# Scores and the w_in-by-attention products taken in fp32 from the loaded tiles, a first weight unit in two steps, and casts moved to the end of a quad

## The diff under test

The scores of both batches and all pieces are computed with one fp32 matmul each on the loaded tiles in place of three fp32r matmuls on split parts; the splitting of q, k, w_in and the attention matrix is gone, and each w_in chunk of batch 0 has its own buffer (batch 1: three in turn). The squares of a group are written to a tile of their own. VectorE alone adds the squares of batch 0. Batch 1's score groups start one pair later. The first weight unit is cast in two parts, and the high casts of weight units and the small steps of batch 1's softmax move to the end of a quad in ScalarE's and VectorE's streams.

```diff
             def group0(g):                                   # TensorE
-                s, rs = g % 2, g % QK_SLOTS
+                rs, count = g % QK_SLOTS, group_tiles(g)[1]
                 pe.wait_ge(qk_loaded[rs], g // QK_SLOTS * 32 + 32)
                 for m in range(CK):
-                    for t in ((0, 1) if g == 0 else (G - 1,)):
-                        ins = nc.tensor.matmul(X[:, m, 0:C], qk_raw[:, rs, 1, t, m * P:(m + 1) * P],
...
-                    pe.wait_ge(qk_lo_done, g)
-                    ins = scores([qk_parts[:, s, a] for a in range(2)], G - 1, lambda m: X[:, m, 0:C], False)
+                    if g == GROUPS - 1 and m == CK - 1:
+                        norms0()
+                    for t in range(count):
+                        ins = scores(qk_raw[:, rs], t, m, X[:, m, 0:C], g == t == 0,
+                                     g == GROUPS - 1 and t == count - 1)
                 ins.then_inc(s_done, 1)
...
+            def scores(raw, t, m, out, first, last):
+                return nc.tensor.matmul(out, raw[:, 1, t, m * P:(m + 1) * P], raw[:, 0, t, :], start=first, stop=last,
+                                        skip_group_check=True)
...                                                           # piece
-                    x = [tuple(src[:, a, c, :] for a in range(2)) for c in range(CK)]
-                    w = [tuple(a_t[b][:, a, c, m * P:(m + 1) * P] for a in range(2)) for c in range(CK)]
-                    ins = products(piece_bank(b, n)[:, m * 2 * P:(m + 1) * 2 * P], w, x, m == 0, True)
+                    for c in range(CK):
+                        ins = nc.tensor.matmul(piece_bank(b, n)[:, m * 2 * P:(m + 1) * 2 * P],
+                                               a_t[b][:, c, m * P:(m + 1) * P], src[:, c, :], start=m == c == 0,
+                                               stop=c == CK - 1, skip_group_check=True)
...
-        GROUP_QUADS = [(0, n) for n in (4, 5, 6)] + [(1, n) for n in (0, 1, 2, 4, 5, 6)]
-        GROUP_QUADS += [(i, n) for i in (2, 3, 4) for n in (1, 2, 4, 5, 6)]
+        GROUP_QUADS = [(i, n) for i in (1, 2, 3, 4) for n in (1, 2, 3, 4, 5, 6)]
...                                                           # after batch 0's scores, TensorE
             transposes(0)
-            for n in range(4):
+            pe.wait_ge(x_lo_done, 1)
+            nc.tensor.matmul(banks(0)[2], xp[:, 0, HI, 0:P], xp[:, 0, HI, :], start=True, stop=True, ...)
+            for n in range(3):
                 piece(0, n)
-            pe.wait_ge(x_lo_done, 1)
-            wait_unit(pe, 0)
-            nc.tensor.matmul(banks(0)[2], w7[:, 0, HI, 0, :], xp[:, 0, HI, :], start=True, stop=True, ...)
             m1(quads[0])
             m5(quads[0])
+            piece(0, 3)
...                                                           # ScalarE, after batch 0's scores
             x_hi(0, 0)
+            x_hi(0, 1)
             A.activation(warm[:, :], ones[:, 0:1], ACT.Exp)
-            for n in range(4):
-                win_hi(n)
+            x_hi(0, 2)
+            wo_hi(0, "A", 0)
+            x_hi(0, 3)
+            wo_hi(0, "A", 1)
             exps(0)
-            x_hi(0, 1)
-            x_hi(0, 2)
-            a_t_hi(0)
-            for n in range(4, 8):
-                win_hi(n)
+            copy_at(0)
+            x_hi(0, 4)
+            x_hi(0, 5)
+            x_hi(0, 6)
             evac_piece(0, 0)
-            for c in (3, 4, 5):
-                x_hi(0, c)
-            hi7(0, "A", 0)
+            first_hi(0)
+            first_hi(1)
             evac_piece(0, 1)
...
+            def first_hi(part):
+                a, z = ((0, 3), (3, 7))[part]
+                if part == 0:
+                    act.wait_ge(piece_evac, 2)
                 else:
-                    act.wait_ge(piece_done, 8)
...
+                    act.wait_ge(first_t_made, 4)
+                A.activation(w7[:, 0, HI, a:z, :], w7_raw[:, 0, 1 + a:1 + z, :], ACT.Copy).then_inc(w7_hi_done, 1)
...                                                           # gated_quad, ScalarE (hidden_quad likewise)
-                for n in units_at(Q):
-                    hi7(*n)
-                second_batch(Q)
                 if nxt and Q.q == Q.nq - 1:
                     x_hi(Q.g + 1, 4)
                 hi_p1(Q)
...
                 if after is not None:
                     keep_m5(after)
+                for n in units_at(Q):
+                    hi7(*n)
+                second_batch(Q)
                 for n in wo_units_at(Q):
                     wo_hi(*n)
...                                                           # group0, VectorE
-                    V.tensor_copy(qk_parts[:, s, HI, 0, :, :], qk_raw[:, rs, 0, 0:G - 1, :]).then_inc(q_hi_done, 1)
...
-                tot = sq_acc0[:, 0, 0:2, :]
-                V.tensor_tensor(tot, tot, qk_sq[:, s, 0, 0:2, :], ALU.add).then_inc(q_acc_done, 1)
...
-                    for x in range(2):
-                        ins = V.tensor_tensor(qk_parts[:, s, LO, x, :, :], qk_raw[:, rs, x, 0:G - 1, :],
-                                              qk_parts[:, s, HI, x, :, :].bitcast(F32), ALU.subtract)
-                    ins.then_inc(qk_lo_done, 1)
+                tot = sq_acc0[:, :, 0:count, :]
+                V.tensor_tensor(tot, tot, qk_sq[:, g % 2, :, 0:count, :], ALU.add).then_inc(acc_done, 1)
```

More of the change, by code:

```diff
@@ L122, in attention_moe_kernel @@
         qk_raw = at("qk_raw", [P, QK_SLOTS, 2, G, C], F32, W7)
[L123 to L126, removed]
+        qk_sq = at("qk_sq", [P, 2, 2, G, C], F32, W7 + 24576)
+        win_at = [WORK + 2048 * n for n in range(4)] + [OUT + 2048 * n for n in range(3)] + [XP + 10 * 2 * ROW]
+        win0 = [at(f"win0_{n}", [P, CK, 2 * P], F32, win_at[n]) for n in range(FH // 2)]
         ATT = W7 + 8 * UNIT7
         qk1_raw = at("qk1_raw", [P, 2, 2, G1, C], F32, ATT)
-        qk1_parts = at("qk1_parts", [P, 2, 2, 2, G1, C], F32R, ATT + 8192)
+        qk1_sq = at("qk1_sq", [P, 2, 2, G1, C], F32, ATT + 8192)
+        a_t0 = at("a_t0", [P, CK, C], F32, ATT + 16384)
+        sq_acc0 = at("sq_acc0", [P, 2, G, C], F32, ATT + 18432)
         sq_acc1 = at("sq_acc1", [P, 2, G1, C], F32, ATT + 24576)
[L132 to L139, removed]
+        a_t1 = at("a_t1", [P, CK, C], F32, WO)
+        win1 = [at(f"win1_{n}", [P, CK, 2 * P], F32, WO + 2048 * (n + 1)) for n in range(3)]
         a_t = (a_t0, a_t1)
@@ L151, in attention_moe_kernel @@
         qk1_loaded = [sem(f"qk1_loaded{s}") for s in range(2)]
-        win_loaded = [sem(f"win_loaded{s}") for s in range(2)]
-        win1_loaded = sem("win1_loaded")
+        win0_loaded = [sem(f"win0_loaded{n}") for n in range(8)]
+        win1_loaded = [sem(f"win1_loaded{s}") for s in range(3)]
         w7_loaded = [sem(f"w7_loaded{s}") for s in range(2)]
@@ L160, in attention_moe_kernel @@
         sq_done = sem("sq_done")
[L161 to L165, removed]
+        acc_cleared = sem("acc_cleared")
+        acc_done = sem("acc_done")
         s_done = sem("s_done")
@@ L246, in wait_unit @@
             if u == 0:
[L247 removed]
+                engine.wait_ge(first_lo_done, 2)
             else:
@@ L414, in load_qk1 @@
                 if g >= 2:
-                    sp.wait_ge(qk1_acc_done, 4 * g)
+                    sp.wait_ge(qk1_sq_done, g - 1)
+                    sp.wait_ge(s1_done, g - 1)
                 for x in range(2):
@@ L427, in _ @@
             load_raw(0)
-            load_win(0)
-            load_win(1)
+            for n in range(3):
+                load_win0(n)
             load_wo(0, "A", 0)
             load_wo(0, "A", 1)
-            load_win(2)
-            load_win(3)
+            for n in range(3, FH // 2):
+                load_win0(n)
             load_qk1(0)
@@ L471, in _ @@
             pool.memset(sq_acc1[:, :, :, :], 0.0).then_inc(qk1_acc_done, 4)
[L473 to L492, removed]
             def combine7(b, ph, n):
@@ L538, in group_acc @@
                         tot = sq_acc1[:, x, t, :]
-                        pool.tensor_tensor(tot, tot, qk1_raw[:, g % 2, x, t, :], ALU.add)\
+                        pool.tensor_tensor(tot, tot, qk1_sq[:, g % 2, x, t, :], ALU.add)\
                             .then_inc(qk1_acc_done, 2 // group_count(g))
[L542 to L545, removed]
             wo_lo(0, "A", 0)
@@ L561, in _ @@
                     group_acc(g)
-                g = group_at(Q)
-                if g is not None:
-                    group_lo(g)
         @block.tensor
         def _(pe):
[L569 to L575, removed]
+            def scores(raw, t, m, out, first, last):
+                return nc.tensor.matmul(out, raw[:, 1, t, m * P:(m + 1) * P], raw[:, 0, t, :], start=first, stop=last,
+                                        skip_group_check=True)
@@ new lines, in group0, with norms0 @@
+                    for t in range(count):
+                        ins = scores(qk_raw[:, rs], t, m, X[:, m, 0:C], g == t == 0,
```

(135 more changed lines are left out.)

128 lines of the change are left out of this document (27 added, 101 removed).

## The program it belongs to

```python
# q, k, v: (2, 6016, 256) fp32; w_in (256, 2048); w_gate, w_val (256, 1536)
qn = q / (norm(q, axis=1) + 1e-6)
kn = k / (norm(k, axis=1) + 1e-6)
s = kn.transpose(0, 2, 1) @ qn / tau        # 256 x 256 per batch, summed over 6016 rows
s = s - s.max(-1, keepdims=True)
a = exp(s); a /= a.sum(-1, keepdims=True) + 1e-9
x = v @ a                                   # 12032 tokens of 256
h = x @ w_in                                # expert one, 2048 wide
x = (h - tanh(h)) @ w_out
y = (sigmoid(x @ w_gate) * (x @ w_val)) @ w2_out   # expert two, 1536 wide
```

## The kernel as it stood

| what | value |
|---|---|
| time, median of 3 | 2293.11 us |
| the profiled execution | 2291.04 us, span 2289.2 us |
| busy TensorE / VectorE / ScalarE / GpSimd | 2209.1 / 1482.4 / 1348.6 / 461.0 us |
| mean granted TensorE clock | 0.983 of full speed |
| TensorE busy, granted clock, 20 to 60 us (scores of batch 0) | 24.26 of 40 us, 0.99 |
| DMA share and rate, 20 to 60 us | 0.58, 195 GB/s |
| start of the cast of one score group to that two groups later | 33.27 to 41.93 us |
| TensorE busy, 60-80, 80-100, 100-120 us | 16.93, 9.78, 14.90 of 20 us; clock 0.80, 0.67, 0.68 |
| TensorE busy, 160-180, 180-200 us | 16.86, 15.71 of 20 us; clock 0.94, 0.89 |
| TensorE busy, 200 to 600 us | 400 of 400 us, clock 1.00 |
| TensorE busy, 1150-1170, 1220-1240 us | 15.14, 17.57 of 20 us; clock 0.94, 0.86 |
| TensorE busy, 1170-1220 us, by 10 us | 8.12, 9.45, 7.57, 7.54, 7.50; clock 0.95, 0.83, 0.83, 1.00, 0.94 |
| TensorE busy, 1240 to 1300 us | 60 of 60 us, clock 1.00 |

### Profiler output for the unedited kernel

One profiled execution on the slowest core, in us unless ns is written; L12 is line 12 of the kernel. 1 busy time (PEld: TensorE's weight loads), 2 busy tenths in 40 slices (PEclk: granted clock), 3 DMA queues, 4 the chain that ended last, 5 costly groups with the idle time before them and its releaser, 6 DMA issues.

```text
span 2289.2 us, 28470 instructions
## 1 busy us (share of the span) xinstructions
PE 2209.1 (96%) x9847; PEld 1827.6 (80%) x9847; DVE 1482.4 (65%) x2190; ACT 1348.6 (59%) x2256; POOL 461.0 (20%) x597
## 2 busy tenths in 40 slices
PE   5698999999999999999988999999999999999999
PEld 4587888888878888888867888888887888888887
DVE  8665677666766666666544777767776666566654
ACT  4466666666665564555545666666676555455454
POOL 6555433333362000000045100000036100000000
PEclk9799999999999999999999999999999999999999
DMA  5311111120220110100111011011022011010000
GB/s 188 121 36 64 38 64 46 51 68 15 79 72 5 37 36 2 37 10 28 46 33 55 14 37 37 0 37 37 1 82 73 1 37 37 1 37 35 2 19 18
DMA packets 55711, 93.63 MB, mean 41 GB/s; under 512 B 4368, under 2 KB 38416, under 8 KB 55568
## 3 DMA queue, kind: packets, MB, share of 16 engines
q1 hardware_dynamic: 55568, 91.82, 12.0%
HBM read 67.14 MB, written 24.66 MB: 40 GB/s over the span
## 4 chain that ended last, share of the span: by engine, by line
PE 91%; DVE 2%; ACT 2%; issue 2%; POOL 2%; DMA 1%; SPq 0%; ACTq 0%; DVEq 0%
PE ring L351 51%; PE acc L351 39%; DVE qk_parts L1160 1%; DVE qk_parts L1148 1%; POOL w L514 0%; POOL win_parts L486 0%; POOL wo L522 0%; ACT ring L927 0%; DMA raw<-v_t 0%; ACT gp L1005 0%; DMA qk_raw<-k 0%; POOL qk_parts L529 0%; ACT work L970 0%; DMA win_raw<-w_in 0%; ACT w L870 0%
## 5 line engine op out<-in xcount | busy, mean ns | idle before, releaser
L351 PE MATMUL ring<-xp,w 128*128 128x502 f32 x5040 | 1304.0, 393 | 26.2 <-ACT ring L927 25.7
L351 PEld LDWEIGHTS ring<-xp,w 128*128 128x128 f32 x5040 | 954.7, 190 | 230.0 <-ACT ring L927 29.7
L351 PE MATMUL acc<-gp,wo 128*128 128x502 f32 x4032 | 1059.5, 392 | 7.9 <-DVE gp L1319 7.6
L351 PEld LDWEIGHTS acc<-gp,wo 128*128 128x128 f32 x4032 | 765.9, 190 | 172.1 <-DVE gp L1319 12.4
L1273 DVE TENSOR_TENSOR work<-ring,work 128x502 f32<-128x502 f32 x240 | 163.3, 681 | 269.7 <-PE ring L351 266.1
L1319 DVE TENSOR_TENSOR gp<-work,gp 128x502 fp32r<-128x502 f32 x240 | 181.1, 754 | 137.8 <-ACT gp L1005 130.1
L1005 ACT ACTIVATE gp<-work 128x502 fp32r<-128x502 f32 x144 | 89.9, 624 | 301.1 <-DVE work L1299 301.1
L1265 DVE TENSOR_TENSOR ring<-ring,work 128x502 f32<-128x502 f32 x240 | 165.1, 688 | 155.7 <-PE ring L351 144.7
L1324 DVE TENSOR_TENSOR gp<-work,gp 128x502 fp32r<-128x502 f32 x240 | 163.7, 682 | 103.1 <-ACT gp L1013 103.1
L933 ACT ACTIVATE work<-ring 128x502 f32<-128x502 f32 x240 | 141.0, 588 | 75.3 <-PE ring L351 69.5
L927 ACT ACTIVATE ring<-ring 128x502 f32<-128x502 f32 x240 | 137.5, 573 | 21.1 <-PE ring L351 1.5
(11 more groups left out here) (112 smaller groups left out, 1825.8 us busy)
## 6 DMA issues: line engine op xcount, KB each, us to landing
raw<-v_t SPq DMA_DIRECT2D x24, 502.0 KB, 5.1
x_kept<-out_sb SPq DMA_DIRECT2D x24, 502.0 KB, 2.9
raw<-x_kept SPq DMA_DIRECT2D x24, 502.0 KB, 4.9
out_t<-out_sb SPq DMA_DIRECT2D x22, 502.0 KB, 3.2
wo_raw<-w_out SPq DMA_DIRECT2D x28, 256.0 KB, 3.0
qk_raw<-q SPq DMA_DIRECT2D x24, 256.0 KB, 2.7
qk_raw<-k SPq DMA_DIRECT2D x24, 256.0 KB, 3.0
qk_raw<-q SPq DMA_DIRECT2D x15, 384.0 KB, 3.2
```

The source lines that it names most:

```text
L351: ins = nc.tensor.matmul(out, w[c][a], x[c][d], start=first and n == 0, stop=last and n == len(terms) - 1, skip_group_check=True)
```

## Forecast, written ahead of the run

TensorE was taken to bound the steady quads, which the change hardly touches; gains come where TensorE waits. The terms 23.5 + 13 + 20 + 9 - 3.5 make 62 us less, giving 2231 us, range 2217 to 2248.

## On the chip

The kernel now needs 3.3% less time.

The changed kernel takes 2217.74 us (median of four runs, 2216.97 to 2221.07) against 2293.23 us before; the ratio is 0.9674, with a 95% interval of 0.9657 to 0.969. That is 75.5 us less. The profiled execution is the longest of its four, 2221.07 us.

A forecast was written before the change was run, and what follows sets the result against it.

The forecast's parts named there:

- Scores of the first batch: Batch 0 score groups: six fp32 matmuls cut a group from 4.33 to 2.61 us, saving 23 to 24 us over 15 groups.
- Norms to the first quad: Norms to the first quad's sixth product: without w_in splitting, 30.7 us falls to about 17 us, saving 13 us.
- Casts that hold ScalarE's stream: Gated quads with a piece: casts at the quad's end return most of 3.9 us in each of six, 20 us.
- The first eight quads: From 160 to 200 us: 7.4 us idle and some 3 us of lost clock should go too, 9 us.
- The counter-term: Fp32 form costs 0.1 us more in each of 24 score groups and 13 pieces, 3.5 us in all.
- The feared half clock: Fp32 scores at half clock: a group takes 5.2 us, late-cast waits eat the rest, about 2300 us; slower given 0.02.

## Afterwards

### Why the direction was right and the gain larger than forecast

The prediction was a gain of 62 us to 2231 us, with a range of 2217 to 2248. It was 75.5 us, to 2217.74 us, just inside the low end. The main cause is that the kernel stopped splitting q, k and w_in into high and low parts for products that TensorE does at nearly the same price in fp32. The work on those splits set the pace at the start (there together with additions on GpSimd that the change took away too) and held up the streams between the large products. Two of the places make most of it: with the first batch's scores alone in fp32 (and VectorE alone adding the squares) the kernel took 2267.02 us against 2294.72, and with the small steps of the second batch, its w_in split among them, merely moved behind the seed it took 2268.31 us. These two are 54 us, if they add; they act a thousand us apart. The seed is ScalarE's copy of a quad's first product into the bank where the later ones add to it.

By stretches, with quads counted from 0, and with the 4.2 us set aside by which the profiled execution of the changed kernel started late, the gain is 38.2 us up to quad 0 (36.5 forecast), 10.1 us from there to quad 112 (9), 24.7 us in the eight quads with the second batch's pieces (20) and 2.6 us behind them (nothing). These gains are what is left after the dearer matmuls, for which the forecast took off another 3.5 us. So no term was far off in size, but the time lies only 0.7 us inside the range, and two of the terms (the eight quads with pieces and the first eight quads) came from another cause than the one given: that they held in size is luck.

**Scores of the first batch: mechanism right, term somewhat small.** The prediction took a group from 4.33 to 2.61 us and saved 23 to 24 us. With this one part alone, the square root of the norms started at 51.76 us in place of 77.45, and 25.7 us arrived undiminished at quad 0. The term was too small by the prediction's own figures: 4.33 - 2.61 is 1.72 us, not 1.6, in each of 15 groups. Measured, a group takes 2.59 us, which makes 26.1 us. The second pass of norms, not in the sum, took 2.8 us of it back. Another 2.4 us are a remainder, not measured by itself; they fit the start, where the kernel before waited 6.63 us for the first subtractions and began its first twelve split matmuls at 16.03 us, at a clock of 0.50, while the fp32 scores of the same group began at 8.65 us. In steady state the price read from two rows was right: the loads of the changed kernel were issued every 2.59 us, each released by the scores that freed its buffer, so TensorE set the pace, as forecast. DMA had little left: its share was 0.91 to 0.94 from 20 to 40 us. The timeline of the changed kernel, two such issues:

```profile
32.09 0.33 SPq L349 DMA_DIRECT2D qk_raw<-q  x1
...
34.68 0.33 SPq L349 DMA_DIRECT2D qk_raw<-q  x1
```

What the casts and subtractions cost before was in part GpSimd's doing. VectorE was busy 40.00 of 40 us from 20 to 60 us, and its operations took far longer in places where a GpSimd addition of squares ran. The timeline of the kernel before, the same cast twice:

```profile
28.88 0.41 DVE L1148 CAST qk_parts<-qk_raw 128x512 fp32r<-128x512 f32 x1
...
32.81 2.70 POOL L482 TENSOR_TENSOR sq_acc<-sq_acc,qk_sq 128x1024 f32<-128x1024 f32 x1 [0.69 <-ACT qk_sq L807]
...
33.19 2.60 DVE L1148 CAST qk_parts<-qk_raw 128x512 fp32r<-128x512 f32 x1
```

The change also gave these additions to VectorE. An estimate from its short operations (cast 0.41 us, two subtractions of 0.68, one addition of all squares 1.76) is 3.5 us for a split group without GpSimd, against 4.33 before and 2.59 in fp32. So perhaps half of what a group saved came from that, and no run took the two apart.

The fp32 form costs 0.433 us per matmul of 256 columns (a piece of four in 1.73 us); three fp32r matmuls cost 0.41 us in the scores before (twelve in 1.64 us) and 0.36 us in a stream of large products (twelve in 1.45 us). The Trainium skill, FP8 and Floating Point Precision, section TensorE Precision Notes, gives true FP32 four passes through the array. The trace agrees roughly: 0.433 us is 3.6 times one fp32r matmul of 0.121 us.

**Norms to the first quad: right in size, the reason only in part.** The prediction added up 17 us in place of 30.7, which is 13.7, and wrote 13 us saved; it was 13.2 (32.31 to 19.12 us up to the first quad's sum), or 12.6 between the prediction's own two points (30.65 to 18.05 us). But it gave the late low parts of w_in as the reason, and these are the smaller share. With the first batch's w_in products in fp32 and all else as before, the stretch still took 27.62 us, so 4.7 us come from the splits and the earlier loads of w_in. The other 8.5 us come from what the change does besides: the order of the first casts and the first unit in two steps. Which of those two gives how much was not measured.

**Casts that hold ScalarE's stream: the gain was right in kind, its cause was wrong.** The prediction blamed the weight casts, put them at the end of a quad and expected 20 us in the quads that make the second batch's eight w_in products. The stretch got 24.67 us shorter. Yet with these casts and the second batch's small steps put back into the middle of the changed kernel it stayed at 74.06 us, and with only the weight casts moved in the kernel before it stayed long (100.92 us, 2291.4 us in all). What held the stream was the high split of w_in (L841). It writes the one buffer that the previous w_in product reads, and TensorE runs that product last in the same quad, while the seed without which TensorE can't go on to the third product of the next quad stands behind the split in ScalarE's stream. The timeline of the kernel before shows the loop in one quad:

```profile
1176.52 1.60 PE L351 MATMUL ring<-win_parts,a_t 128*128 128x256 f32 x12
1178.22 0.63 ACT L841 ACTIVATE win_parts<-win_raw 128x512 fp32r<-128x512 f32 x1 [3.06 <-PE ring L351]
1178.75 0.61 ACT L1005 ACTIVATE gp<-work 128x502 fp32r<-128x502 f32 x1
...
1179.26 0.57 ACT L970 ACTIVATE work<-ring 128x502 f32<-128x502 f32 x1
...
1179.92 0.57 ACT L927 ACTIVATE ring<-ring 128x502 f32<-128x502 f32 x1
...
1180.55 2.32 PE L351 MATMUL ring<-xp,w 128*128 128x502 f32 x6 [2.43 <-ACT ring L927]
```

The last row needs care: the wait of 2.43 us is followed by six matmuls in 2.32 us, which take 1.53 us elsewhere in this view, so a quad loses to the wait and again to the lower clock behind it (mean 0.92 from 1150 to 1220 us). TensorE's waits for the seed alone, 17.0 us in seven waits, tell some two thirds of the 24.67. Moving the split behind the seed, with the split kept, brought 26.4 us, and with it ScalarE's waits for TensorE ahead of the split fell from 33.2 to 1.8 us. Whether a second buffer for the split w_in would have done the same was not tried.

The size was off as well: the prediction counted six quads at most of 3.9 us each. There are eight pieces, and the eight quads together took 98.73 us before and 74.06 after, 3.1 us each.

**The first eight quads: right in size, wrong in cause.** The prediction put the idle 7.4 us and some 3 us of lost clock from 160 to 200 us down to the casts too and took 9 us. With the score groups in the same quads as before, the stretch was 9.5 us shorter. The place of the casts did nothing for it: with the weight casts alone moved in the kernel before it took 105.74 us (102.63 before), and with them put back in the changed kernel 87.77 us (87.78 with them at the end). In the kernel before, ScalarE's squares of a score group waited for GpSimd's four subtractions ahead of the tanh. The timeline of the kernel before:

```profile
169.83 3.26 POOL L529 TENSOR_TENSOR qk_parts<-qk_raw,qk_parts 128x256 fp32r<-128x256 f32 x4
...
173.13 1.06 ACT L899 ACTIVATE qk_raw<-qk_raw 128x1024 f32<-128x1024 f32 x1 [3.82 <-POOL qk_parts L529]
...
174.09 0.57 ACT L948 ACTIVATE work<-ring 128x502 f32<-128x502 f32 x1
...
176.80 2.10 PE L351 MATMUL acc<-gp,wo 128*128 128x502 f32 x6 [3.14 <-DVE gp L1319]
```

The squares waited because they overwrote the tile that the subtractions read. Scores in fp32 need no such subtraction, and the changed kernel writes the squares to a tile of their own besides. That the later start of the groups was not the cause is shown by the early start put back: 2218.28 us. That this wait was the one that mattered is read from these rows, not tried, and neither was a tile of their own for the squares with the splits kept, which would have removed it too.

**The place of the weight casts: a few us elsewhere.** With the casts and the second batch's small steps put back into the middle, the kernel took 2224.22 us, and three stretches were 6.0 us longer: 4.4 us in quads 48 to 54 and 168 to 180, 1.6 us in quads 60 to 72. The first two belong to the weight casts: with these alone moved to the end in the kernel before, they got 3.0 and 1.9 us shorter, and quads 60 to 72 did not change (93.02 to 92.99 us). The third goes with the small steps (91.94 us with these alone moved). In the kernel before, moving the casts gave 0.1% in all, at the edge of what the runs resolve, with quads 0 to 8 and 112 to 120 3.1 and 2.2 us longer. It is a matter of a few us, not of twenty.

**The counter-term: too small.** The prediction took 0.1 us more for each of 24 score groups and 13 pieces, from the matmuls of the first batch's scores. Between the large products the fp32r form is cheaper than there: with 21 groups in the same quads, quads 8 to 40 took 359.79 us before and 363.69 us with the groups started early, 0.19 us more per group, and a piece took 1.73 us in place of 1.45. That makes about 8 us (24 x 0.19 + 13 x 0.28), not 3.5, and it is contained in what the stretches gave. The feared half clock did not last through the scores: the granted clock was 1.00 in each of the windows from 15 to 48.6 us. At the very start the profiled execution did run slowly: from 10 to 12 us TensorE was busy 2.00 of 2 us with 6 records, and in the kernel with the casts and small steps put back into the middle, whose code up to quad 0 is the same, with 11. The profile gives 1.00 as the granted clock for both.

### What to carry to other kernels

When an operation on an engine's in-order stream waits for something that a second engine does at the end of a round, and that engine's next round needs what stands behind it, the two take turns: find the last wait ahead of the instruction that the next round needs, and move that one, not the casts that are merely many. A split into high and low parts is paid for on the engines that make it, and there an operation can take six times as long beside another engine's (0.41 and 2.60 us for one cast here). Where one full fp32 matmul costs little more than three reduced ones (0.43 against 0.36 to 0.41 us here), take the split away at the start of the kernel and between the large products, where those engines set the pace. And count rounds in the code before sizing a term: eight pieces, not six.

### What the runs showed of the hardware that was not expected

The granted clock fell while TensorE was busy without a gap. The changed kernel takes its norms in 24 fp32 matmuls of a single column, which the profile records as 48. The windows of their first and their second half (start and end, us, busy us and records of each engine, granted clock, DMA share, GB/s):

```profile
48.60:51.40 2.80, 2.80 (x26) 2.77 (x25) 0.65 (x1) 0.00 (x0) 0.00 (x0) 0.96 1.01 345
51.40:56.50 5.10, 5.10 (x25) 5.10 (x26) 0.00 (x0) 0.00 (x0) 0.00 (x0) 0.50 1.08 364
```

A pass of twelve took 2.85 us at a clock of 0.96 and 5.26 us at 0.50, which is 1.2 GHz, and the next full matmuls ran at 0.50 too, up to 68 us. It fell too in the two other kernels with the same code up to quad 0, the one with casts and small steps put back and the one with the early score groups (second pass 4.50 and 4.45 us in place of 2.8), and in the one with split scores and the first batch's w_in products in fp32, where the only pass took 5.12 us at 0.50; so the fp32 form of the scores is not what it takes. In the kernel before, that pass took 2.73 us at 1.00, and with the first batch's scores alone in fp32 the two passes took 2.73 and 2.82 us at 1.00. What decides between them was not found. The Trainium skill's page TensorE: Matmul & The Clock Gate, section What's actually happening, gives the gate two levels, 1.2 and 2.4 GHz, and says that it follows how busy the array has been. The two levels agree with these windows; a full busy share in the profile did not keep the upper one here.
